# Queries and keys in one buffer, with one VectorE product per level in place of two

**Trace summary.** One profiled execution on the slowest core, in us unless ns is written; L12 is line 12 of the kernel. 1 busy time (PEld: TensorE's weight loads), 2 busy tenths in 40 slices (PEclk: granted clock), 3 DMA queues, 4 the chain that ended last, 5 costly groups with the idle time before them and its releaser, 6 DMA issues. The chain is left out here.

```text
span 1232.7 us, 46295 instructions
## 1 busy us (share of the span) xinstructions
PE 1155.6 (94%) x19931; PEld 1008.4 (82%) x19931; DVE 814.1 (66%) x1631; ACT 619.9 (50%) x1324; POOL 348.5 (28%) x342
## 2 busy tenths in 40 slices
PE   1778899999999999999999999999998999999996
PEld 0447779888797979788797979888877999999996
DVE  5796967777776767777776767635366455545553
ACT  4757365563747365564746465453434333433442
POOL 7140333331606043331605133300002222232222
PEclk9988899999999999999999999999998999999999
DMA  6222321020303021020302020000306533343411
GB/s 167 64 68 41 105 47 35 22 60 3 79 4 77 6 48 35 22 61 3 79 4 62 20 47 9 10 22 4 117 12 203 182 124 98 119 143 132 138 39 31
DMA packets 157141, 78.34 MB, mean 64 GB/s; under 512 B 131020, under 2 KB 144876, under 8 KB 156961
## 3 DMA queue, kind: packets, MB, share of 16 engines
q1 hardware_dynamic: 148560, 59.04, 18.3%
q0 software_dynamic: 4384, 11.88, 3.2%
q10 hardware_dynamic: 4016, 4.73, 1.2%
HBM read 66.15 MB, written 11.06 MB: 63 GB/s over the span
## 5 line engine op out<-in xcount | busy, mean ns | idle before, releaser
L1151 PE MATMUL pO<-wo_sb,hid 128*128 128x384 f32 x576 | 205.3, 495 | 0.2 <-ACT x L946 0.2
L941 ACT ACTIVATE silu<-pGV 128x256 f32<-128x256 f32 x144 | 55.0, 383 | 218.3 <-PE pGV L1137 217.8
L1151 PEld LDWEIGHTS pO<-wo_sb,hid 128*128 128x128 f32 x576 | 102.3, 190 | 56.0 <-issue 0.3
L1135 PE MATMUL pGV<-xT_hi,wg_hi 128*128 128x256 f32 x432 | 133.7, 310 | 0.5 <-DVE hid L724 0.4
L1485 ACT ACTIVATE h_hi<-pH 128x256 fp32r<-128x256 f32 x128 | 49.1, 384 | 165.1 <-PE pH L1430 165.1
L724 DVE TENSOR_TENSOR hid<-silu,pGV 128x256 f32<-128x256 f32 x144 | 59.4, 414 | 100.9 <-ACT silu L941 100.5
L503 POOL TENSOR_TENSOR qcs<-qin,kin 128x384 f32<-128x384 f32 x24 | 24.5, 1021 | 355.3 <-issue 334.3
L1136 PE MATMUL pGV<-xT_lo,wg_hi 128*128 128x256 f32 x432 | 121.0, 280 | 0.0
L1137 PE MATMUL pGV<-xT_hi,wg_lo 128*128 128x256 f32 x432 | 121.0, 280 | 0.0
L1135 PE MATMUL pGV<-xT_hi,wv_hi 128*128 128x256 f32 x432 | 120.9, 280 | 0.0
L1137 PE MATMUL pGV<-xT_hi,wv_lo 128*128 128x256 f32 x432 | 120.9, 280 | 0.0
(11 more groups left out here) (309 smaller groups left out, 3208.0 us busy)
## 6 DMA issues: line engine op xcount, KB each, us to landing
raw<-in_moe_w SPq DMA_DIRECT2D x20, 768.0 KB, 6.4
w_sb<-in_moe_w SPq DMA_DIRECT2D x16, 768.0 KB, 9.7
re<-in_a_re SPq DMA_DIRECT2D x24, 192.0 KB, 2.8
im<-in_a_im SPq DMA_DIRECT2D x24, 192.0 KB, 3.4
qin<-in_q SPq DMA_DIRECT2D x24, 192.0 KB, 2.9
kin<-in_k SPq DMA_DIRECT2D x24, 192.0 KB, 3.6
vin<-in_v SPq DMA_DIRECT2D x24, 192.0 KB, 3.6
routed_rows<-x ACTq DMA_DIRECT2D x24, 192.0 KB, 2.4
```

The costliest lines, as they stand in the source:

```text
L941: s.activation(act_g[f % 2], pGV[f % 2][:, 0:TOKS], ACT.Silu).then_inc(sm["act_ready"], 1)
L1135: mm.matmul(to, hi, x_hi[:, kk, :], start=(kk == 0), stop=False)
L1151: ins = mm.matmul(pO[:, 0:HD], hid[:, f, s_ * P:(s_ + 1) * P], wo_sb[:, f, :], start=(f == 0), stop=(f == NF - 1))
```

**Starting point.**

| | before |
|---|---|
| time, median of 3 runs | 1235.38 us (1233.74 to 1237.87) |
| span of the profiled execution | 1232.7 us (its own time is not listed apart from the three) |
| TensorE (PE) busy | 1155.6 us, 94%, 19931 matmuls |
| VectorE (DVE) busy | 814.1 us, 66%, 1631 instructions |
| ScalarE (ACT) busy | 619.9 us, 50% |
| GpSimd (POOL) busy | 348.5 us, 28% |
| products into `QT`, line 678 | 144 with `PP`: 101.6 us, mean 706 ns |
| products into `KT`, line 680 | 144 with `PP`: 103.7 us, mean 720 ns |

**Computes.**

```python
# recurrence: batch 4, heads 8, seq 768, head_dim 48
mag = sqrt(a_re**2 + a_im**2); scale = minimum(mag, 0.999) / (mag + 1e-6)
ar, ai = a_re * scale, a_im * scale
for t in range(S):
    S_re, S_im = (ar[t] * S_re - ai[t] * S_im + outer(k[t], v[t]),
                  ar[t] * S_im + ai[t] * S_re)
    y[t] = q[t] @ S_re
# MLP on 3072 tokens of 384, width 1536
xn = x / rms(x) * rms_g
x = (silu(xn @ w_gate) * (xn @ w_val)) @ w_out
# one of 8 experts per token, width 1024
e = argmax(xn2 @ en.T / tau); out = p[e] * (relu(x @ w1[e]) @ w2[e])
```

**Change tried.**

`QT` and `KT` become the two halves of one tensor `QK` for each chunk slot. One VectorE instruction goes over both halves with patterns of three free dimensions: the half, the block, the token in the block. Two helpers build the patterns; the decays are read as the neighbour of each half. One semaphore per slot stands in place of two, so that whoever waited for both waits once. The operations, and their order in the list of steps, stay.

```diff
-            QT, KT = (pair(n, [D2, H, CH]) for n in ("QT", "KT"))
+            QK = pair("QK", [D2, 2, H, CH])
+            QT, KT = ([x[:, part, :, :] for x in QK] for part in range(2))
...
-            def halves(x, L, side):
-
-                return x[:, :, :].rearrange("p h t -> p (h t)").rearrange("p (n two l) -> p n two l", two=2, l=L)[:, :, side, :]
+            def halves(u, L, parts):
+
+                whole = QK[u][:, :, :, :]
+                return bass.AP(tensor=whole.tensor, offset=L,
+                               ap=[list(whole.ap[0]), [H * CH - L, parts], [2 * L, H * CH // (2 * L)], [1, L]])
+
+            def neighbours(u, ell, parts):
+
+                pv = pview(u, ell)
+                return bass.AP(tensor=pv.tensor, offset=pv.offset,
+                               ap=[list(pv.ap[0]), [1, parts], [2, H * CH >> (ell + 1)], [0, 1 << ell]])
...
-                                    qr, kl = halves(QT[u], L, 1), halves(KT[u], L, 0)
-                                    dve.wait_ge(q_level[u], i * LEVELS + ell + ONE)
-                                    w.tensor_tensor(qr, qr, pv[:, :, 0:1].to_broadcast([D2, H * nb, L]), ALU.mult).then_inc(q_level[u], 1)
-                                    dve.wait_ge(k_level[u], i * LEVELS + ell + ONE)
-                                    w.tensor_tensor(kl, kl, pv[:, :, 1:2].to_broadcast([D2, H * nb, L]), ALU.mult).then_inc(k_level[u], 1)
+                                    dve.wait_ge(qk_level[u], i * LEVELS + ell + ONE)
+                                    w.tensor_tensor(halves(u, L, 2), halves(u, L, 2), neighbours(u, ell, 2), ALU.mult).then_inc(qk_level[u], 1)
...
                                     if ell:
-                                        pe.wait_ge(q_level[u], i * LEVELS + ell + ONE)
-                                        pe.wait_ge(k_level[u], i * LEVELS + ell + ONE)
+                                        pe.wait_ge(qk_level[u], i * LEVELS + ell + ONE)
```

More of the change, by code:

```diff
@@ L336, in build @@
             decays_loaded, qk_loaded, v_loaded = per_slot("decays_loaded"), per_slot("qk_loaded"), per_slot("v_loaded")
-            q_level, k_level, p_level = per_slot("q_level"), per_slot("k_level"), per_slot("p_level")
+            qk_level, p_level = per_slot("qk_level"), per_slot("p_level")
             g_ready, a_copied, a_high = per_slot("g_ready"), per_slot("a_copied"), per_slot("a_high")
@@ L441, in _ @@
                     pool.sem_inc(sm["tp_ready"], TA)
-                    for each in (sm["thr_ready"], sm["state_ready"], sm["carry_ready"], sm["x_ready"], sm["h_ready"], sm["lg_copied"], sm["x2_ready"], *a_copied, *a_high, *k_level, *q_level):
+                    for each in (sm["thr_ready"], sm["state_ready"], sm["carry_ready"], sm["x_ready"], sm["h_ready"], sm["lg_copied"], sm["x2_ready"], *a_copied, *a_high, *qk_level):
                         pool.sem_inc(each, ONE)
@@ L828, in body @@
                                     act.wait_ge(sm["y_ready"], n0 + u + 1)
-                                    act.wait_ge(k_level[u], i * LEVELS + ONE)
+                                    act.wait_ge(qk_level[u], i * LEVELS + ONE)
                                     act.wait_ge(sm["kv_ready"], n0 + u + 1)
@@ L1072, in body @@
                                 u = x
-                                pe.wait_ge(k_level[u], (i + 1) * LEVELS + ONE)
+                                pe.wait_ge(qk_level[u], (i + 1) * LEVELS + ONE)
                                 for c in range(TF + 2 * u, TF + 2 * u + 2):
@@ L1085, in body @@
                                 pe.wait_ge(a_high[u], (i + 1) * A_COPIES + ONE)
-                                pe.wait_ge(q_level[u], (i + 1) * LEVELS + ONE)
+                                pe.wait_ge(qk_level[u], (i + 1) * LEVELS + ONE)
                                 pe.wait_ge(v_loaded[u], (i + 1) * 16)
```

**Outcome.** The edit hardly moved the run time (+0.32%).

| | before | after |
|---|---|---|
| time, median | 1235.72 us (10 runs, 1233.74 to 1237.87) | 1239.41 us (10 runs, 1236.08 to 1243.97) |
| ratio, 95% interval | 1 | 1.0032 (1.0017 to 1.0047) |
| profiled execution: its time, span | span 1232.7 us | 1241.86 us, span 1239.9 us |
| VectorE busy, instructions | 814.1 us, 1631 | 801.0 us, 1463 |
| the products | 336, lines 678 and 680 | 168, line 686 |

The kernel became slower by 3.7 us, although VectorE got what it was to get. The times of the changed kernel lie in two groups, 1236.1 to 1237.5 and 1241.3 to 1244.0 us; the profiled execution belongs to the longer.

What follows compares the result with a forecast made beforehand. The prediction took TensorE to bound the kernel where the change acts, VectorE having slack. It summed 0.8 us from the filling part and 1.5 us from waits to about 2 us gained: 1233 us, 8 times in 10 between 1227 and 1238.

Steps and rivals of the forecast that it cites:

- the joined product would take 1.22 us: On VectorE, one product of 1024 elements per partition replaces a pair of 1.28 us, saving 0.06 us per pair, 10 us over 168.
- nearly all in slack: In the steady part, 190 to 330 us, VectorE is busy for 104.44 of 140 us, so most of its saving gains nothing.
- its part on, 0.8 us: In the filling part, 60 to 190 us, only the first pass's 14 pairs lie near the path that sets the end: 0.8 us.
- what a wait less is worth to TensorE: Ahead of levels, one of three waits goes: 0.03 us at 144 places, 4 us at most, about a third counted, 1.5 us.
- The prediction's strongest way to slower: Long instruction meets GpSimd or runs slower per element: 0.5 us more per product, 7 us of first-pass TensorE waits, 1242 us.

**Why the prediction was wrong.**

**What was right.** The prediction said that the joined product would take 1.22 us and save about 10 us of VectorE's time, nearly all in slack. It takes 1.21 us, and VectorE is busy for 801.0 us in place of 814.1. Only the time up to 190 us, while the pipeline fills, was to pass its part on, 0.8 us, and even that gave nothing: the first pass's last level begins at 83.74 us, where it began at 83.48, held up by ScalarE both times.

**The step that failed: what a wait less is worth to TensorE.** The prediction put 0.03 us on each of the 144 places where TensorE waits once less, and counted about a third of it, 1.5 us, as gained. The median gap ahead of a level is 0.20 us before and after, and only 24 wait records left TensorE's stream, 686 to 662: two waits share one record, so dropping one of a pair drops a record only at the last level of each chunk. That gain is not seen. What the waits do to the fetching of TensorE's instructions had no term in the sum, and this was the larger effect, with the other sign: a net loss of 3.7 us in the first measurement. The prediction's strongest way to slower, a long VectorE instruction that delays TensorE by 7 us while the pipeline fills, was not the way either: the last level there came 0.26 us later.

**The main cause: the 24 missing records moved the rest of TensorE's stream against the fetches that bring it.** With the two VectorE products kept and only 24 records of repeated waits left out at the same places, the kernel took 1239.71 us, 1.0035 times the kernel before (1.0022 to 1.0048), as slow as the change at its first measurement. With the whole change kept and 24 records of idle waits put back, it took 1234.99 us (0.9997, 0.9982 to 1.0012). Put back in one place at the very start, they gave 1234.35 us (1.0001, 0.9989 to 1.0013). So the records need not stand where they were, it is enough that the stream behind them moves back, and the joined product costs nothing that was seen.

**How it takes time.** TensorE's instructions come in packets of 16,384 bytes. In the small fp32 matmuls of the recurrence TensorE uses up its instructions faster than in the MLP: 48 matmuls, which are 96 records (a weight load and a matmul each), run from 868.65 us to 869.46 us, 0.02 us each, where those of the MLP start 0.12 us apart. When a packet starts too late for such a run, TensorE stands still in time that the profile calls "issue", as it waits for nothing that the profile shows; in all traces the stalls of 0.9 us or more end 2.2 to 2.9 us after the start of a packet. All 60 stalls of over 0.5 us between 200 and 900 us, in seven traces, stand at the same place in a block of 256 records, and three of those blocks stop the stream in every trace: the stalls belong to the edges of what is fetched, and not to the matmuls that happen to stand there. The last pass's products ran in one piece before; after, they stop for 1.76 us behind the thirtieth matmul. Five traces, before and after and with records taken out or put back, have these stalls at counts of matmuls, from the program's start, that go with the records: at 4096 and 10008 with them at their places, at 4087 and 10003 with them all at the start, at 4099 and 10015 without, and without them at 6993, 14420 and 17445 as well, at none of which the kernel before has one. TensorE's "issue" time from 200 to 900 us was 9.4 us before, 12.8, 12.7 and 11.7 in three traces after, 13.1 with the records taken from the kernel before, 7.7 with them put back at their places and 10.5 with them at the start.

The Trainium skill, "Runtime: NRT & Kernel Launch", section "Instruction fetch mechanics", says that each engine's instructions are refilled in blocks of 16 KiB, or 256 instructions, and that crossing a block costs little, mostly hidden. The trace agrees on the block, 148 packets of 16,384 bytes and stalls at one place in 256 records, and not on the cost here: single stalls of up to 1.9 us from 200 us on.

**How much.** The loss was measured twice, as 1.0032 (1.0017 to 1.0047) and 1.0013 (1.0000 to 1.0025). Beside the second, with the records put back eight of twelve runs were faster than the fastest of the changed kernel, and the old kernel with 24 records fewer was 3.0 us slower than it (1239.71 against 1236.68 us); so that records are the cause is firmer than what they cost. In part the difference between executions is TensorE's clock. In a trace of the changed kernel whose time was 1241.86 us, the granted clock falls to its half level right behind the stall of 1.76 us, and ten matmuls of the output projection take 5.19 us, where eight take 2.85 us before. In another, of 1236.79 us, a stall of 1.80 us at the same place leaves the clock full. The mean clock of 0.96 over 45 us is worth about 1.7 us of the 5.1 us between these two (an estimate); the rest is in part stalls of other lengths.

**What stays open.** What makes a packet start early or late was not found: a block's edge moves by at most 12 matmuls with the 24 records, but some starts moved by about 80, as 866.5 us at count 17286 before against 871.80 us at 17368 after. No run moved the packets by themselves, so that a late packet is what stops TensorE rests on the places and times of the stalls. Why the clock falls behind the stall in one execution and not in another is open too. Between matmuls 2900 and 17700 the first pair of traces differs by 7.8 us (696.2 to 704.0), of which 4.0 are idle time of TensorE and 1.7 the fallen clock; 2.1 us are not accounted for.

**What to carry to other kernels.**

Here TensorE was busy 94% of the time and its instructions were brought in 148 packets while it ran; 24 wait records fewer moved every block behind them, and that outweighed a saving of 13 us of VectorE's time that lay in slack. Before a change of half a per cent is put down to its arithmetic, keep the change and restore the busy engine's number of instructions, and change that number alone in the old kernel. In a trace, look for "issue" idle time inside a run of like instructions, and compare its place by count, not by time: the count of all the engine's records, taken modulo the 256 that a packet brought here, told at once what the stalls had in common.

**What was not expected of the hardware.**

- TensorE stalled for up to 1.9 us inside runs of small matmuls without any semaphore, always at the same place in a block of 256 of its records, the long stalls ending 2.2 to 2.9 us after a packet of the instruction queue began. Three traces of the changed kernel all have stalls at counts 4099, 6993, 10015, 11526, 14420 and 17445, but of 0.58 to 1.91 us, and others come and go, as at 8504 with 0.12, 0.67 and 1.15 us.
- Many products that overlap GpSimd's work took about 0.8 us more whether short or long: the joined one 2.02 us in place of 1.21, the separate ones 1.49 in place of 0.68 each, and a product of 32 elements 0.79 in place of 0.18. Not all did: of 15 joined products (with `PP`) that overlapped it in the first trace after, nine took 1.9 to 2.05 us, two 1.33 and 1.65, and four at most 1.21; what decides it is not shown.
